# Merging the attention runs on TensorE, and one exponential per block, in a fused attention, channel-mix and gated-convolution kernel

## What was changed

From the third half on, the scores of both kinds are issued in one slot, and so are the values of both kinds. For that, strided scores of even halves go to banks 6 and 7, and strided values of halves from the third on go to the second half of each values bank. The values of the last half's strided block are no longer cut in two parts. In halves 1 to 7 (all but the first) VectorE subtracts the maximum from the whole block in one operation, ScalarE takes one exponential of the block, without bias or running sum, and VectorE sums each tile in one reduction before the division.

```diff
-    PLAN = ((1, 2, 4, 8), (4, 5, 9, 12))
+    PLAN = ((1, 2, 4, 9), (1, 3, 6, 9))
     SECOND = ((2, 3, 5, 7), (5, 6, 9, 11))
...
-            bank = BS_FIRST if h == 0 and kind == STR else BS
+            bank = BS if kind == LOC or h == 1 else BO if h else BS_FIRST
...
+        def strided_column(h):
+            return BANK // 2 if h > 1 else 0
...
             def scores(h, i):
-                wait(pe, maxed, tiles_at(h, i) if h else 0)
+                wait(pe, maxed, tiles_at(h, i if h == 1 else 0) if h else 0)
...
             def values(h, i):
-                    wait(pe, o_copied, n)
+                    wait(pe, o_copied, block_at(h) if h > 1 else n)
...
-                                o0 = JH * THREE * at
+                                o0 = strided_column(h) + JH * THREE * at
...
             def exps(h, i):
-                wait(act, negmax, n + 1)
-                tiles = range(blocks(h)[i][2])
-                for a in tiles if part is None else tiles[SET_S * part:SET_S * part + SET_S]:
+                wait(act, lowered, n + 1)
+                tiles = blocks(h)[i][2]
+                if h:
+                    e = sm[:, r, 0:w * tiles]
+                    nc.scalar.activation(e, e, ACT.Exp, scale=SCALE).then_inc(exped, 1)
+                    return
+                for a in range(tiles):
                     e = sm[:, r, w * a:w * (a + 1)]
                     nc.scalar.activation(e, e, ACT.Exp, bias=nb[:, r, a:a + 1], scale=SCALE,
                                          accum_out=den[:, r, a:a + 1]).then_inc(exped, 1)
...
             def mask_and_max(h, i):
-                nc.vector.tensor_scalar(nb[:, r, 0:tiles], mx[:, r, 0:tiles], -SCALE, None, ALU.mult)\
-                  .then_inc(negmax, 1)
+                if h:
+                    e = sm[:, r, 0:w * tiles].rearrange("p (a k) -> p a k", a=tiles)
+                    nc.vector.tensor_tensor(e, e, mx[:, r, 0:tiles].unsqueeze(2).to_broadcast([P, tiles, w]),
+                                            ALU.subtract).then_inc(lowered, 1)
+                else:
+                    nc.vector.tensor_scalar(nb[:, r, 0:tiles], mx[:, r, 0:tiles], -SCALE, None, ALU.mult)\
+                      .then_inc(lowered, 1)
...
             def normalize(h, i):
-                wait(dve, exped, tiles_at(h, i + 1))
+                wait(dve, exped, TILES_A + n + 1 - block_at(1) if h else tiles_at(h, i + 1))
+                e = sm[:, r, 0:w * tiles].rearrange("p (a k) -> p a k", a=tiles)
+                if h:
+                    nc.vector.tensor_reduce(den[:, r, 0:tiles], e, mybir.AxisListType.X, ALU.add).then_inc(summed, 1)
+                    wait(dve, summed, n + 1 - block_at(1))
...
             def copy_out(h, i):
-                wait(dve, o_done, n + 1)
+                wait(dve, o_done, block_at(h + 1) if h > 1 else n + 1)
```

More of the change, by code:

```diff
@@ L227, in attention_channel_mix_gated_conv @@
         turned = sem("turned")
-        s_done, maxed, negmax = sem("s_done"), sem("maxed"), sem("negmax")
-        exped, den_up, den_inv, normed = sem("exped"), sem("den_up"), sem("den_inv"), sem("normed")
+        s_done, maxed, lowered = sem("s_done"), sem("maxed"), sem("lowered")
+        exped, summed, den_up, den_inv, normed = sem("exped"), sem("summed"), sem("den_up"), sem("den_inv"), sem("normed")
         p_turned = sem("p_turned")
@@ L354, in of_slot, with strided_out @@
             return [i for i, at in enumerate(SECOND if h == 1 else PLAN) if at[step] == slot]
-        def strided_out(c, pairs, which):
+        def strided_column(h):
+            return BANK // 2 if h > 1 else 0
+        def strided_out(h, pairs, which):
             r0, r1 = (THREE * SET_S, STRIDE) if which else (0, THREE * SET_S)
             bank = values_bank(0, which)
-            src = ps[:, bank + pairs[0]:bank + pairs[-1] + 1, 0:JH * (r1 - r0)].rearrange("p a (r j) -> p a r j", j=JH)
+            c, x0 = h % 2, strided_column(h)
+            src = ps[:, bank + pairs[0]:bank + pairs[-1] + 1, x0:x0 + JH * (r1 - r0)]
+            src = src.rearrange("p a (r j) -> p a r j", j=JH)
             dst = xT[:, PAIRS + pairs[0]:PAIRS + pairs[-1] + 1, 1:1 + S].rearrange("p a (j r) -> p a r j", r=STRIDE)
@@ L624, in scores, with values @@
                 mm.then_inc(s_done, 1)
-            def values(h, i, part=None):
+            def values(h, i):
                 n, c = block_at(h, i), h % 2
@@ L670, in values @@
                     twos = [order[n:n + 2] for n in range(0, tiles, 2)]
-                    if part is not None:
-                        twos = twos[:SET_S // 2] if part == 0 else twos[SET_S // 2:]
                     for two in twos:
@@ L686, in values @@
                                                           start=(k == 0), stop=(k == c))
-                if part != 0:
-                    mm.then_inc(o_done, 1)
+                mm.then_inc(o_done, 1)
             def attention(h, slot):
                 for i in of_slot(h, 3, slot):
[L692 to L698, removed]
+                    values(h, i)
                 for i in of_slot(h, 0, slot):
@@ L941, in _, with exps @@
         def _(act):
-            def exps(h, i, part=None):
+            def exps(h, i):
                 n, w = block_at(h, i), width(h, i)
                 r = n % RING
-                wait(act, negmax, n + 1)
-                tiles = range(blocks(h)[i][2])
-                for a in tiles if part is None else tiles[SET_S * part:SET_S * part + SET_S]:
+                wait(act, lowered, n + 1)
[5 more added lines that the diff above has]
+                for a in range(tiles):
                     e = sm[:, r, w * a:w * (a + 1)]
@@ L954, in attention @@
                 for i in of_slot(h, 1, slot):
[L955 to L958, removed]
+                    exps(h, i)
             def mlp(h, s):
@@ L1237, in normalize @@
                 wait(dve, den_inv, n + 1)
-                e = sm[:, r, 0:w * tiles].rearrange("p (a k) -> p a k", a=tiles)
                 nc.vector.tensor_tensor(e, e, rden[:, r, 0:tiles].unsqueeze(2).to_broadcast([P, tiles, w]),
@@ L1259, in copy_out @@
                     else:
-                        src, dst = strided_out(c, range(PAIRS), which)
+                        src, dst = strided_out(h, range(PAIRS), which)
                     copied = nc.vector.tensor_copy(dst, src)
@@ L1265, in attention @@
                 for i in of_slot(h, 3, slot):
[L1266 to L1270, removed]
+                    copy_out(h, i)
                 for i in of_slot(h, 2, slot):
```

## The computation

```python
scores = scale * np.matmul(q, k.transpose(0, 1, 3, 2))      # q, k, v: (4, 8, 576, 64)
mask_local = (rel >= 0) & (rel < 32)                        # heads 0 to 3
mask_strided = (rel >= 0) & (pos[None, :] % 32 == pos[:, None] % 32)   # heads 4 to 7
scores = np.where(masks[None, :, :, :], scores, -1000000000.0)
scores = scores - np.max(scores, axis=-1, keepdims=True)
attn = np.exp(scores)
attn = attn / (np.sum(attn, axis=-1, keepdims=True) + 1e-09)
x = np.matmul(attn, v)                                      # regrouped to (4, 576, 512)

xk = mu_k * x + (1.0 - mu_k) * x_prev
xr = mu_r * x + (1.0 - mu_r) * x_prev
k = np.maximum(xk @ w_k, 0.0)                               # w_k: (512, 1024)
v = k * k @ w_v                                             # w_v: (1024, 512)
r = 1.0 / (1.0 + np.exp(-(xr @ w_r)))                       # w_r: (512, 512)
x = r * v

h = np.maximum(x @ w_in, 0.0)                               # w_in: (512, 1024)
conv_out = sum of conv_w[k] * hp[:, k:k + S, :], k = 0, 1, 2
out = h * gate @ w_out                                      # gate = sigmoid(conv_out)
```

## The kernel as it stood

| | |
|---|---|
| time, median of 3 runs | 516.36 us (515.5 to 517.45) |
| profiled execution, own time | 517.33 us |
| span of that execution | 515.5 us |
| TensorE (PE) busy | 506.7 us (98%) |
| VectorE (DVE) busy | 374.5 us (73%) |
| ScalarE (ACT) busy | 313.8 us (61%) |
| GpSimd (POOL) busy | 136.4 us (26%) |
| 127 to 164 us | PE busy 37.00, DVE 24.13, ACT 22.86 us |
| 164 to 201 us | PE busy 36.46, DVE 25.23, ACT 22.71 us |
| 201 to 238 us | PE busy 37.00, DVE 23.71, ACT 23.14 us |

### Its profile

One profiled execution on the slowest core, in us unless ns is written; L12 is line 12 of the kernel. 1 busy time (PEld: TensorE's weight loads), 2 busy tenths in 40 slices (PEclk: granted clock), 3 DMA queues, 4 the chain that ended last, 5 costly groups with the idle time before them and its releaser, 6 DMA issues.

```text
span 515.5 us, 15225 instructions
## 1 busy us (share of the span) xinstructions
PE 506.7 (98%) x6103; PEld 467.9 (91%) x6106; DVE 374.5 (73%) x895; ACT 313.8 (61%) x834; POOL 136.4 (26%) x171
## 2 busy tenths in 40 slices
PE   8899999999999999999999999999999999999997
PEld 6577999999999999999999999898998899889985
DVE  4769986775667667657676499699679918986990
ACT  3489379098197286295494484378378527855752
POOL 8029974262022352022373161600000000000000
PEclk9899999999999999999999999999999999999999
DMA  9983334353243352242212604122204020410003
GB/s 204 228 258 57 67 84 70 59 158 62 51 97 69 103 121 58 71 69 61 79 48 98 275 5 160 70 91 117 83 2 161 11 92 1 160 68 16 1 1 102
DMA packets 102171, 46.24 MB, mean 90 GB/s; under 512 B 91476, under 2 KB 91604, under 8 KB 102100
## 3 DMA queue, kind: packets, MB, share of 16 engines
q1 hardware_dynamic: 97150, 37.62, 28.3%
q0 software_dynamic: 2208, 6.98, 3.8%
q10 hardware_dynamic: 2742, 0.66, 0.7%
HBM read 32.26 MB, written 12.98 MB: 88 GB/s over the span
## 4 chain that ended last, share of the span: by engine, by line
PE 78%; DVE 12%; ACT 6%; issue 4%; POOL 0%; DVEq 0%; POOLq 0%
PE ps L914 20%; PE ps L759 6%; PE ps L760 6%; PE ps L761 6%; PE ps L857 6%; PE ps L859 6%; PE ps L860 6%; PE ps L810 5%; PE ps L811 5%; PE ps L812 5%; ACT sm L949 3%; PE ps L622 2%; PE ps L684 2%; PE ps L745 2%; PE ps L818 1%
## 5 line engine op out<-in xcount | busy, mean ns | idle before, releaser
L552 POOL TENSOR_TENSOR k_lo<-k,k_hi 128x288 fp32r<-128x288 f32 x64 | 59.2, 934 | 119.2 <-ACT k_hi L972 119.1
L810 PE MATMUL ps<-k_hi,wb_hi 128*128 128x288 f32 x256 | 76.1, 297 | 0.0
L811 PE MATMUL ps<-k_lo,wb_hi 128*128 128x288 f32 x256 | 75.5, 295 | 0.0
L812 PE MATMUL ps<-k_hi,wb_lo 128*128 128x288 f32 x256 | 75.5, 295 | 0.0
L857 PE MATMUL ps<-x_hi,wi_hi 128*128 128x288 f32 x224 | 66.0, 295 | 1.1 <-DVE x2s L1329 1.0
L759 PE MATMUL ps<-xk_hi,wa_hi 128*128 128x288 f32 x224 | 67.0, 299 | 0.0
L859 PE MATMUL ps<-x_lo,wi_hi 128*128 128x288 f32 x224 | 66.3, 296 | 0.0
L760 PE MATMUL ps<-xk_lo,wa_hi 128*128 128x288 f32 x224 | 66.1, 295 | 0.0
L761 PE MATMUL ps<-xk_hi,wa_lo 128*128 128x288 f32 x224 | 66.1, 295 | 0.0
L914 PE MATMUL ps<-wb_hi,g_hi 128*128 128x512 f32 x144 | 56.9, 395 | 0.0
L914 PE MATMUL ps<-wb_lo,g_hi 128*128 128x512 f32 x144 | 56.9, 395 | 0.0
(11 more groups left out here) (131 smaller groups left out, 1266.2 us busy)
## 6 DMA issues: line engine op xcount, KB each, us to landing
x_raw<-x2d SPq DMA_DIRECT2D x12, 576.0 KB, 5.3
x2d<-xt POOLq DMA_DIRECT2D x8, 576.0 KB, 3.9
out_dram<-ob SPq DMA_DIRECT2D x16, 256.0 KB, 2.1
raw<-in_q_dram SPq DMA_DIRECT2D x96, 36.0 KB, 1.9
raw<-in_k_dram SPq DMA_DIRECT2D x96, 36.0 KB, 1.9
x2d<-x2s SPq DMA_DIRECT2D x4, 576.0 KB, 4.5
wk_raw<-in_moe_w_k_dram SPq DMA_DIRECT2D x4, 512.0 KB, 7.5
wv_raw<-in_moe_w_v_dram SPq DMA_DIRECT2D x4, 512.0 KB, 6.0
```

Source lines behind the costliest of these rows:

```text
L552: nc.gpsimd.tensor_tensor(k2_lo[:, m], k2[:, m % K2RING], k2_hi[:, m].bitcast(F32), ALU.subtract).then_inc(k2_done, 1)
L810: nc.tensor.matmul(dst, wb_hi[:, f, cols], k2_hi[:, f, :], start=(f == 0), stop=False)
L811: nc.tensor.matmul(dst, wb_hi[:, f, cols], k2_lo[:, f, :], start=False, stop=False)
L812: mm = nc.tensor.matmul(dst, wb_lo[:, f, cols], k2_hi[:, f, :], start=False, stop=(f == FT - 1))
```

## Measured

The kernel now needs 3.5% more time.

The changed kernel takes 535.29 us (median of 5 runs, 534.04 to 536.12) against 516.36 us; the ratio is 1.0353, with a 95% interval of 1.0335 to 1.037. It was forecast at 514.0 us.

The account below looks back on a forecast made before the run. TensorE was taken to bound the kernel where the change acts. Fewer runs (2.6 us) and the idle 0.54 us gone save about 3.1 us, less 0.7 us for late VectorE and ScalarE: 514.0 us, range 511.3 to 517.6 us.

Parts of the forecast that it names:

- The time moves only by what TensorE's sequence costs and by waits put into it.: In the changed stretches TensorE is busy for all of 37 us or all but 0.54 us; VectorE and ScalarE have 10 us spare.
- Thirteen runs fewer at 0.2 us each, 2.6 us.: Halves 2 to 7 and the last: 13 fewer runs of small matmuls, each saving about 0.2 us of entry and exit, 2.6 us.
- Twenty exponentials of 0.5 us a half become two of under 1 us, and the wait of 0.54 us goes.: ScalarE's softmax: fewer exponentials should remove TensorE's idle 0.54 us in 164 to 201 us, behind an operation queued after exponentials.
- VectorE's longer chain is level with TensorE at slot 9 and costs a few tenths.: Odd halves, slots 1 to 9: VectorE's work of about 13 us against 12.8 us; 0.7 us taken off, with ScalarE's queued activations.
- The way to the slower side that was named: Every half: VectorE about 1 us late at slot 9, ScalarE stops TensorE 0.3 us; 521 us; slower by over 0.5%: 0.15.

## Review

### Why the prediction was wrong

The forecast was 514.0 us; the kernel took 535.29 us. The main cause is that TensorE ran out of instructions inside the merged runs of small matmuls, and that its clock fell to half around most of these gaps. The changed kernel's trace has 7.1 us of idle time with no releaser behind 25 us (1.98, 2.07, 0.16, 1.95 and 0.94 us), and 20.5 us at half clock against none before. In these stretches some 70 large matmuls start 0.24 us apart instead of 0.14 us on average, and the small ones are slower too, so about 8 us are lost there. Waits for other engines are the third part, 5.7 us against 0.5 us before. Together these are 20.3 us more; less the forecast saving of 2.6 us that makes 17.7 us, and the spans differ by 18.2 us.

Not all of the clock's part comes from missing instructions: the stretch of 6.8 us in the eighth half follows a wait of 1.28 us for VectorE's probabilities, and that in the fourth half follows such a wait (1.68 us) and a gap without a releaser (2.07 us) together. The gap of 0.94 us behind merged scores had no half clock behind it.

**"The time moves only by what TensorE's sequence costs and by waits put into it."** This is the step that failed. It took for granted that matmuls which stand in the program can be issued. A run of 88 local and 176 strided matmuls is 528 instructions with their weight loads, in 3 us; instructions come in packets of about 256, and none of the traces has two packets less than 3.28 us apart. The gaps without a releaser in the changed kernel stand 5.00, 9.99 and 6.99 packets of matmuls and loads apart, all at the same place in a packet, and each ends 1.3 to 1.4 us after a packet has landed. That it is the supply and not the order of the work is shown by moving the packets alone: the kernel before, with nothing changed but 128 more instructions at its start, took 530.33 us and got gaps of 1.87 and 1.52 us inside its strided values, with half clock behind both; with 256 more, one whole packet, those gaps and that half clock were gone and the stretch behind the start was back at 461.2 us, against 461.6 us before and 469.8 us with 128 more. The Trainium skill (Runtime: NRT & Kernel Launch, section "Instruction fetch mechanics") says that the instruction memory is refilled in blocks of 256 instructions while the current ones run, and that this is mostly hidden. The 48 packets of the trace agree with the block's size; that it is hidden holds for large matmuls here, and not for runs of small ones.

**Thirteen runs fewer at 0.2 us each, 2.6 us.** The forecast took each run that goes away to save its entry and exit. The size fits: in the fifth half, where nothing starved, entering and leaving the merged values cost 0.2 us once, and the losses counted above exceed the difference of the spans by 2.1 us. No run shows the saving by itself. It was small beside what it risked.

**Twenty exponentials of 0.5 us a half become two of under 1 us, and the wait of 0.54 us goes.** ScalarE did become free, 279.8 us busy against 313.8 us, and each exponential took 0.67 us on average, but ScalarE bound next to nothing: with the new softmax alone, in the old slots, the wait of 0.54 us was gone and the kernel still took 516.41 us (ratio 1.0007). With the merged runs the wait came back larger: two subtractions and 20 masked tiles in slot 1 made VectorE late with the xr tiles (inputs of the next products), ScalarE stood behind them, and TensorE waited 1.63 us for a PSUM bank while the sixth half's attention ran. The timeline of ScalarE there:

```profile
193.56 0.80 ACT L946 ACTIVATE sm<-sm 128x704 f32<-128x704 f32 x1 [1.05 <-DVE sm L1225]
195.97 0.43 ACT L988 CAST xr_hi<-mixed 128x288 fp32r<-128x288 f32 x1 [1.61 <-DVE mixed L1308]
198.20 0.43 ACT L988 CAST xr_hi<-mixed 128x288 fp32r<-128x288 f32 x1 [1.80 <-DVE mixed L1308]
198.54 0.40 ACT L964 ACTIVATE k<-ps 128x288 f32<-128x288 f32 x1
```

L964 frees the bank. TensorE has four banks for these products, filled one by one in 1.6 us each, and stopped at 197.4 us, so the bank had been full since about 192.6 us, before either cast; but L964 stands behind the casts in ScalarE's order.

**VectorE's longer chain is level with TensorE at slot 9 and costs a few tenths.** The transposed probabilities were late by 1.68 us in the fourth half and by 1.28 us in the eighth. The subtraction of a wide block took 1.34 us where 0.9 us was taken. The way to the slower side that was named, late VectorE and ScalarE, did happen, but it is the smaller part: with both values one slot later TensorE waited for no probabilities from the third half on, and the kernel still took 533.82 us.

**Which merge.** With the values merged and the scores left apart the kernel took 531.92 us, with the scores merged and the values left apart 522.81 us, and with the scores merged and the values cut into three runs 525.31 us, with no gap inside the values. The long run of values is what the change could not afford. Merged scores cost some microseconds as well. What stays open: with three runs of values, the waits and gaps (5.7 us idle in the three longest) and about 1.5 us of clock explain some 7 of the 8 us lost behind the start; the rest was not traced.

### What to carry to other kernels

Before small matmuls are put together into one run, count the instructions, weight loads among them, against the pace of the instruction queue in the same trace. In this kernel runs of more than one packet's worth within the shortest distance of two packets (352 instructions in 2 us, 528 in 3 us) starved the engine or not by where the blocks began, and the longer ones more often. The sign is a gap marked "issue" in the middle of a run that ends a fixed time after an instruction packet lands, and a whole number of packets from the other such gaps. A kernel that has such runs is also sensitive to anything that lengthens the program ahead of them, so a timing difference of a few per cent can come from the phase of the blocks alone (2.6% here for 128 instructions). Before a small edit is believed or discarded, shift the program by half a packet, and compare the stretch behind the place of the shift, since the added instructions cost time of their own.

### What the runs showed of the hardware that had not been expected

128 small instructions more at the start, in a kernel otherwise the same, cost 13.1 us (530.33 against 517.22 us, run beside it); 256 more cost 4.4 us (521.51 against 517.12 us), all in the start.

The granted clock fell to 0.50 after a gap of only 1.3 us when it lay in or between runs of small matmuls (the last half of the change: 1.28 us of waiting between 88 and 176 small matmuls, then 6.8 us at half clock). Gaps of 1.41 and 1.69 us with large matmuls on both sides left it at 1.00 in the kernel with three runs of values. The runs of 176 small matmuls without a gap did not lower it either. A gap is not always enough among small matmuls: with the values alone merged, one of 1.88 us inside the third half's strided values left the clock at 1.00. Nor are large matmuls always a shelter: with the merged runs and the old softmax, a wait of 1.89 us between large matmuls, with one of 0.53 us two microseconds ahead of it, was followed by 6.8 us at 0.50. The Trainium skill (TensorE: Matmul & The Clock Gate, Part 1) ties the two levels to how busy the engine has been of late. The traces agree as far as they go: behind 25 us, every stretch at 0.50 in the attention stage comes with idle time just ahead of it or in it.
